# The first batch's value sums on GpSimd, and zero products on TensorE during the first loads

### What is the reference?

```python
# attention, 2 batches, 8 heads, 768 positions, head size 64
k_sum = k.reshape(B, H, nb, block, D).max(axis=3)       # blocks of 32
v_sum = v.reshape(B, H, nb, block, D).mean(axis=3)
scores_all = concat([where(|i - j| < 16, q @ k.T / 8, -1e9),
                     q @ k_sum.T / 8 + log(block)])
x = softmax(scores_all) @ concat([v, v_sum])
# then: causal attention of 4 experts, each token takes its best 2, weighted
out = sum(gate[e] * (softmax(causal(x @ wq[e] @ (x @ wk[e]).T)) @ (x @ wv[e]) @ wo[e]))
# then: a mixing of positions of rank 32, and a two-layer perceptron
u = out + (out.T @ U @ V).T
return u + relu(u @ w_ch1) @ w_ch2
```

### What was edited?

The first batch's four block sums of the values go from VectorE (one reduction for each pair) to GpSimd, which adds halves in five operations for each pair, with `y_all` as scratch; the second batch's stay on VectorE. TensorE runs 52 products of zeros into bank 7 ahead of its first wait, and VectorE zeroes their operand first of all.

```diff
+IDLE_PRODUCTS = 52
+        idle = sb("idle", [P, 2 * P], BF16)
...
+            tree = y_all[:].rearrange("p i e d -> p (i e d)")[:, 0:NBLK * BLOCK // 2].rearrange(
+                "p (n k) -> p n k", n=NBLK)
+
+            def block_sums(raw, out):
+
+                rows = raw.rearrange("p (n k) -> p n k", k=BLOCK)
+                step(nc.gpsimd.tensor_tensor(tree, rows[:, :, 0:BLOCK // 2], rows[:, :, BLOCK // 2:BLOCK], ALU.add))
+                k = BLOCK // 4
+                while k > 1:
+                    step(nc.gpsimd.tensor_tensor(tree[:, :, 0:k], tree[:, :, 0:k], tree[:, :, k:2 * k], ALU.add))
+                    k //= 2
+                step(nc.gpsimd.tensor_tensor(out.unsqueeze(2), tree[:, :, 0:1], tree[:, :, 1:2], ALU.add))
+
             pool.wait_ge(keys_loaded[PAIRS - 1], 16)
             load_item(0)
-            pool.wait_ge(vcols_loaded[PAIRS - 1], 16)
-            load_item(1)
+            pool.wait_ge(sums_zeroed, 1)
+            for p in range(PAIRS):
+                pool.wait_ge(vcols_loaded[p], 16)
+                if p == PAIRS - 1:
+                    load_item(1)
+                block_sums(vT[:, p, :], v_sums[:, p // 2, p % 2, WK:KEYS])
+                pool.sem_inc(sums_made, 1)
...
+            nc.vector.memset(idle[:], 0.0).then_inc(idle_zeroed, 1)
             for s in range(Q_RING):
...
-                    if step == 0 and b == 0:
-                        value_sums(b, 0)
...
-                    if step < 3 and b == 0:
-                        value_sums(b, step + 1)
...
+            pe.wait_ge(idle_zeroed, 1)
+            for _ in range(IDLE_PRODUCTS):
+                mm(bank(7, 0, 2 * P), idle[:, 0:P], idle[:], start=True, stop=True)
+
             pe.wait_ge(band_made, 1)
```

More of the change, by code:

```diff
@@ L263, in build @@
         swapped = [sem(f"swapped{e}") for e in range(E)]
-        pool_step, queries_zeroed, band_made, ident_made, sums_zeroed, causal_made, mixing_made, before_made = names(
-            "pool_step queries_zeroed band_made ident_made sums_zeroed causal_made mixing_made before_made")
+        idle_zeroed, pool_step, queries_zeroed, band_made, ident_made, sums_zeroed, causal_made, mixing_made, before_made = names(
+            "idle_zeroed pool_step queries_zeroed band_made ident_made sums_zeroed causal_made mixing_made before_made")
         vwin_ones, vexp_ones, weights_split, wo_split, prep_split = names(
```

### Where does the old version spend its time?

The page is one execution under the profiler, slowest core; times in us unless marked ns, Lnnn a source line. Parts: engine busy times, 40 slices in busy tenths (PEclk is TensorE's granted clock), DMA queues, the critical chain, the costliest instruction groups (busy, mean ns, idle before and its releaser), DMA issues.

```text
span 452.3 us, 8017 instructions
## 1 busy us (share of the span) xinstructions
PE 432.5 (96%) x3292; PEld 369.0 (82%) x3292; DVE 186.4 (41%) x418; ACT 165.1 (36%) x358; POOL 67.7 (15%) x69
## 2 busy tenths in 40 slices
PE   0899999999899999999999999999999999999997
PEld 0788988889788988989788888888888888888885
DVE  6668556884677376552441542210111111111110
ACT  1487137775775138762221322221111113111112
POOL 4287300000000505200533330000000000000000
PEclk9999999999999999999999999999999999999999
DMA  8886026802246135000322410002000002000002
GB/s 243 245 203 154 28 70 188 233 2 62 64 117 197 43 95 184 2 3 1 104 102 74 141 46 2 0 1 93 0 1 0 0 1 93 1 0 0 1 0 93
DMA packets 25348, 32.68 MB, mean 72 GB/s; under 512 B 14720, under 2 KB 14736, under 8 KB 25312
## 3 DMA queue, kind: packets, MB, share of 16 engines
q1 hardware_dynamic: 24656, 29.57, 22.4%
q0 software_dynamic: 656, 2.60, 1.9%
HBM read 25.87 MB, written 3.15 MB: 64 GB/s over the span
## 4 chain that ended last, share of the span: by engine, by line
PE 88%; ACT 4%; DVE 3%; DMA 2%; SPq 1%; issue 0%; ACTq 0%; DVEq 0%
PE ps L943 21%; PE ps L944 21%; PE ps L942 21%; PE ps L1015 5%; PE ps L897 4%; PE ps L996 3%; PE ps L924 3%; PE ps L981 2%; PE ps L910 2%; DMA vT<-in_v_cols 2%; PE ps L936 2%; PE ps L983 2%; ACT probs L514 1%; PE ps L1023 1%; SPq L310 1%; DVE neg_max L748 1%
## 5 line engine op out<-in xcount | busy, mean ns | idle before, releaser
L796 DVE SCALAR_TENSOR_TENSOR h_lo<-ps,h_hi 128x512 fp32r<-128x512 f32 x48 | 33.2, 692 | 141.1 <-ACT h_hi L553 140.4
L553 ACT ACTIVATE h_hi<-ps 128x512 fp32r<-128x512 f32 x48 | 28.8, 600 | 144.4 <-PE ps L944 144.2
L944 PE MATMUL ps<-h_hi,w2b_lo 128*128 128x512 f32 x156 | 61.4, 393 | 0.0
L943 PE MATMUL ps<-h_lo,w2b_hi 128*128 128x512 f32 x156 | 61.3, 393 | 0.0
L942 PE MATMUL ps<-h_hi,w2b_hi 128*128 128x512 f32 x156 | 60.7, 389 | 0.0
L897 PE MATMUL ps<-k_win,q_bd 128*128 128x120 f32 x192 | 28.1, 294 | 13.0 <-DVE k_win L644 11.5
L943 PE MATMUL ps<-y_lo,wf_hi 128*128 128x512 f32 x96 | 38.1, 397 | 0.0
L942 PE MATMUL ps<-y_hi,wf_hi 128*128 128x512 f32 x96 | 38.0, 396 | 0.0
L944 PE MATMUL ps<-y_hi,wf_lo 128*128 128x512 f32 x96 | 38.0, 396 | 0.0
L897 PEld LDWEIGHTS ps<-k_win,q_bd 128*128 128x128 f32 x192 | 25.8, 208 | 13.9 <-issue 13.6
L943 PEld LDWEIGHTS ps<-h_lo,w2b_hi 128*128 128x128 f32 x156 | 29.3, 188 | 7.2
(11 more groups left out here) (135 smaller groups left out, 858.0 us busy)
## 6 DMA issues: line engine op xcount, KB each, us to landing
v_win<-in_v_rows SPq DMA_DIRECT2D x24, 195.0 KB, 3.0
stage<-in_w_up SPq DMA_DIRECT2D x8, 512.0 KB, 4.0
w_stage<-in_w_down SPq DMA_DIRECT2D x16, 256.0 KB, 4.4
kT<-in_k_cols SPq DMA_DIRECT2D x8, 400.0 KB, 6.2
q_bd<-in_q_tiles SPq DMA_DIRECT2D x48, 64.0 KB, 4.1
vT<-in_v_cols SPq DMA_DIRECT2D x8, 384.0 KB, 6.2
q_b<-q_a SPq DMA_DIRECT2D x16, 192.0 KB, 3.2
out_t<-out_sb SPq DMA_DIRECT2D x11, 256.0 KB, 2.0
```

Source lines behind the costliest of these rows:

```text
L553: nc.scalar.activation(h_hi[:, n % 2, :], bank(4 + n % 2), ACT.Relu).then_inc(h_hi_made, 1)
L796: nc.vector.scalar_tensor_tensor(h_lo[:, n % 2, :], bank(4 + n % 2), 0.0, h_hi[:, n % 2, :], ALU.max, ALU.subtract).then_inc(h_ready, 1)
L943: mm(out, w_hi, x_lo, start=False, stop=False, skip_group_check=True)
L944: return mm(out, w_lo, x_hi, start=False, stop=stop, skip_group_check=True)
```

### What were the times without the change?

| | |
|---|---|
| time, median of 3 runs | 452.5 us (452.44 to 453.35) |
| time of the profiled execution | 454.12 us |
| its span | 452.3 us |
| TensorE (PE) busy | 432.5 us, 96% |
| VectorE (DVE) busy | 186.4 us, 41% |
| ScalarE (ACT) busy | 165.1 us, 36% |
| GpSimd (POOL) busy | 67.7 us, 15% |
| DMA, mean over the span | 72 GB/s |

### What happened to the run time?

Run time went up by 1.4%.

The changed kernel takes 459.22 us (458.66 to 460.04), the kernel before, beside it on the same chip, 452.93 us (452.44 to 454.63). The ratio is 1.0138 with a 95% interval of 1.0114 to 1.0162: slower by 6.3 us, 0.2 us above the top of the range.

The account below looks back on a forecast made before the run. The prediction took the start as bound by the value-column loads, with TensorE busy throughout from about 24 us; 452.5 + 2.8 (later fourth sum) + 1.7 (low clock) = 457.0 us, range 454.7 to 459.0.

Parts of the forecast that it names:

- The direction and the mechanism: First batch's value sums: fourth ends later, TensorE waits, first scores' gain is lost; chance 0.87 for slower, 0.06 for faster.
- the 2.8 us for the later end of the fourth sum: First batch's fourth value sum: ends near 23.6 us on GpSimd instead of 20.79 on VectorE, adding 2.8 us.
- 2.4 us for one pair on GpSimd: Five dependent additions of halves, 744 outputs: 1.9 us plus some 0.5 us of gaps and fixed cost.
- The clock: TensorE's wait for the sums: after 5 us without work low speed may return, costing about 2 us; 1.7 us counted.
- The zero products: Ahead of TensorE's first wait: they warm it, shortening the first three score steps by up to 1 us each.

### Why was the prediction wrong by a little, and right on the cause?

**The main cause.** The change is slower by 6.3 us because the first batch's value sums end later on GpSimd than they did on VectorE, and TensorE, which limits everything behind them, waits for the last of them. In the profiled executions its transpose of the sums starts at 24.39 us instead of 20.84, and everything behind moves with it. With the sums alone put back on VectorE and the zero products kept, the transpose started at 18.61 us and the kernel took as long as before (ratio 0.9994, 0.9962 to 1.0025). With the products alone taken out, the loss stayed (460.4 us).

**The direction and the mechanism were right.** The prediction said that the fourth sum would end later, that TensorE would stand idle for some 5 us, that its clock might fall in that wait, and that what the first scores gained would be lost there. All four show. The fourth sum ends at 24.29 us instead of 20.79. The wait is 6.59 us, and the granted clock goes to 0.50 in it. The first four score steps end at 17.80 us instead of 19.42, and the transpose starts later all the same. With 56 products of zeros put into the wait as well, the clock stays at 1.00 and the time is 458.0 us. The Trainium skill, "TensorE: Matmul & The Clock Gate", under "What's actually happening", says that the low clock is the default and that activity lifts it; these runs agree, with 0.50 in the empty wait and 1.00 in the one filled with products.

**The step that failed is the 2.8 us for the later end of the fourth sum.** The prediction had 2.4 us for one pair on GpSimd and the third load, at 18.14 us, as the gate. That gave 23.6 us for the end of the fourth sum, 2.8 us after the 20.79 us on VectorE, and the 2.8 us were added to the median of 452.5 us. Both ends of this difference were off.

The later end: measured, one pair takes 2.78 to 2.98 us with its five dependent operations. In the quickest case these take 1.00, 0.59, 0.39, 0.27 and 0.23 us for 384, 192, 96, 48 and 24 outputs, with about 0.08 us between each two: half the outputs take much more than half the time. GpSimd falls behind with the first pair and no later load is waited for. Ahead of the fourth pair come 0.60 us without work and 0.56 us for issuing a transfer. From 11.29 us the four pairs and what lies between them take 13.0 us and end at 24.29, 0.7 us later than forecast.

The earlier end: the 20.79 us come from the profiled execution of the kernel before. That execution took 454.12 us, 1.6 us more than the 452.5 us to which the difference was added, and the table before the prediction showed both. Its loads were late: with VectorE doing the sums in another execution, the fourth load let GpSimd go on at 17.79 us instead of 19.88, and the fourth sum began at 17.61 instead of 19.84. From the transpose of the sums on, both executions take 431.5 us, so all that sets them apart lies ahead of it; why the loads were late is not shown. GpSimd's sums gain nothing from earlier loads but the first, as they are behind from the first pair on. So the distance between the two kernels is 5.2 us in the profiled executions (459.35 less 454.12) and 6.3 us in the medians. Counted from the median, the later end of the sums is worth about 5.1 us instead of 2.8 (3.5 us by the traces and the 1.6 us of the late execution). That is an estimate, as no execution of the kernel before at its median left a trace.

The forecast's own sum, with what the profiled executions show, comes out: 457.0 us, plus 1.6 for the late execution, plus 0.7 for the sums, less 0.4 for the clock, plus 0.5 for the rest, is 459.4 us, and the profiled execution of the changed kernel took 459.35. The last two of these terms nearly cancel, which is luck.

**The clock was sized nearly right.** 1.7 us were set aside for it, and the changed kernel shows 1.30: from the transpose of the sums to the first normalised tile 7.96 us instead of 6.66. It varies with where the clock falls: 2.07 us with the products out, 2.32 us with three pairs on GpSimd and the fourth on VectorE.

**The zero products did less than forecast.** The forecast was up to 1 us less for each of three score steps. In the changed kernel the products end at 8.37 us, the first keys are ready only at 10.43, and the clock has fallen by 11 us: the first band product, the 480 columns that end a step's scores, takes 0.61 us, as before. With the sums back on VectorE the idle stretch was 1.70 us instead of 2.05, the clock stayed up and the band product took 0.37 us, and even then the kernel was no faster.

**One term was not foreseen.** With GpSimd's weight splits moved by 3 to 4 us, one of them now coincides with VectorE's scaling of keys at 37.07 us, which takes 1.89 us instead of 0.35 and holds up the normalisation; 0.4 us go into the end. Before, the same operation took 1.30 and 0.97 us beside such a split without showing in the end. The Trainium skill, "SBUF — State Buffer", "Who interferes with whom", says that VectorE's `tensor_scalar`, which this scaling is, can need the pair of ports that VectorE shares with GpSimd, and that the one that issues first holds the pair for its whole instruction. The end of the scaling, 0.22 us behind that of GpSimd's subtraction, agrees, as do the two longer scalings of the kernel before (0.21 us behind the GpSimd operation beside them).

**The sum, measured.** Against the execution with the sums on VectorE (span 450.1 us, mean granted clock 1.000), the changed kernel has 5.78 us for the later start of the transpose (24.39 less 18.61), 1.30 us for the clock and 0.42 us for the rest, above all the stalled scaling: 450.1 + 7.5 = 457.6 us, its span. The same sum for the kernel before is 450.1 + 2.23 = 452.3 us, its span. These are sums of single executions, and the one with 450.1 us was the fastest of its kernel (451.89 us, median 453.37), so the 7.5 us are more than the 6.3 us between the medians.

### What carries over to other kernels?

Moving work off a busy engine helps only if the end of its last piece comes no later: ask when that piece ends on the new engine, queue and all, and not what the old one gains. A reduction made of halvings pays for each dependent step, here on GpSimd still 0.23 us and a gap of 0.08 us for as few as 24 outputs, and a sequence of such work should be laid end to end from its first input, with everything the engine does in between. Do not add a delay that is read from one execution to the median of others: here the profiled execution was 1.6 us late, and that was the larger part of the miss. And spend nothing on speeding up what stands ahead of a wait that something else ends.

### What did the runs show of the hardware that was not expected?

Behind the zero products TensorE's clock fell in some executions and not in others. With an idle stretch of 2.05 us ahead of the first scores (the changed kernel) and of 2.11 us (products in the wait as well) the granted clock was at 0.50 from 11 us on, within 1 us of the first scores. With 1.70 us (sums back on VectorE) and 0.90 us (only the last pair back) it stayed up. At the turn to the second batch, where TensorE waits 0.28 and 1.51 us for ScalarE in every trace, it fell in one execution and stayed up in the five others; the fall cost that one 1.6 us. So the length of the last idle stretch alone does not tell whether the clock falls.

The kernel before may have the same: in the series beside these runs, its executions with a mean granted clock of 1.000 took 452.4 to 453.5 us, those with 0.996 took 454.1 to 455.3 us, and one with 0.992 took 457.3 us. That it falls at the same place there was not seen, as the one trace of it has no low stretch in that place.

Products of zeros keep the clock up and lift it. Through the 6.28 us of products in the wait the granted clock was 1.00. In the changed kernel 11 of the zero products at the start fall into the stretch from 2 to 4 us and 20 into that from 4 to 6 us.

The granted clock in the windows of the kernel before is 1.00 at the very start, while its band product takes 0.61 us at 13.32 and 15.41 us and 0.37 us from 17.52 on:

```profile
12.00:14.00 2.00, 2.00 (x11) 1.89 (x10) 0.99 (x2) 0.00 (x0) 0.00 (x0) 1.00 0.97 319
```

In the changed kernel 0.61 us goes with a granted clock of 0.50. The first low stretch of these programs has to be read from the durations, not from that column.
